# The decay sums move into a key bank, behind the first query transposes

### What does this kernel compute?

```python
for t in range(S):
    new_re = ar * S_re - ai * S_im        # ar, ai: a_re, a_im, magnitude capped at 0.999
    new_im = ar * S_im + ai * S_re
    S_re, S_im = (new_re + k[t] (x) v[t], new_im)
    y[:, :, t] = np.einsum('bhd,bhde->bhe', q[:, :, t], S_re)
...
x = (h * np.cos(h)) @ w_out               # h = y @ w_in
...
out[mask] = gate_w * eom * (np.maximum(x[mask] @ w1[e], 0.0) @ w2[e])   # for each expert e
```

### What does the change do?

The sums of tiles 0 and 1 stay in bank 0. From tile 2 on they go into `bank[KEYS[0]]` (bank 1, otherwise the transposed first key half's), directly behind the first query transposes of tile n, once that key half has been copied out. ScalarE takes the exponentials of tile n+2 behind its copies of tile n's keys and first query half, where it took those of tile n+1 at the head of the step. TensorE waits for the exponentials before it transposes the next tile's keys into the bank. The sums no longer wait for the wrapped phases; each phase sum does, as it still goes into bank 0.

```diff
@@ ScalarE: decays, step
-            nc.scalar.activation(eq[:, n % 2, :], bank[0][:, 0:M], ACT.Exp, scale=0.5)
-            nc.scalar.activation(ek[:, n % 2, :], bank[0][:, 0:M], ACT.Exp, scale=-0.5).then_inc(exps, 1)
+            sums = bank[0 if n < 2 else KEYS[0]][:, 0:M]
+            nc.scalar.activation(eq[:, n % 2, :], sums, ACT.Exp, scale=0.5)
+            nc.scalar.activation(ek[:, n % 2, :], sums, ACT.Exp, scale=-0.5).then_inc(exps, 1)
...
-            if n + 1 < NT:
-                decays(n + 1)
+            if n == 0:
+                decays(1)
             turning = at_tile == 1 and j + 1 < NG
             if not turning:
                 copy_k(n, 0)
             copy_k(n, 1)
             copy_q(n, 0)
+            if n + 2 < NT:
+                decays(n + 2)
@@ TensorE: phase, front_sums, and the loop over the tiles
             starts = n % C == 0
+            if n >= AHEAD:
+                pe.wait_ge(wrapped, n)
...
-            wait(pe, exps, n)
-            if n >= 2:
-                pe.wait_ge(wrapped, min(n + AHEAD - 1, NT))
-            mm(bank[0][:, 0:M], upto[:, :], tile(logd, n), start=True, stop=True).then_inc(front, 1)
+            if n < 2:
+                wait(pe, exps, n)
+                dst = bank[0]
+            else:
+                pe.wait_ge(kT_copied[0], n - 1)
+                dst = bank[KEYS[0]]
+            mm(dst[:, 0:M], upto[:, :], tile(logd, n), start=True, stop=True).then_inc(front, 1)
...
         for n in range(NT):
+            if n >= 1:
+                pe.wait_ge(exps, min(n + 2, NT))
             turn_keys(n, 0)
             turn_keys(n, 1)
             turn_queries(n, 0)
+            if n + 2 < NT:
+                front_sums(n + 2)
             if n % C < C - 1:
                 outer(n)
             if n > 0:
                 output(n - 1)
             turn_queries(n, 1)
             if n + AHEAD < NT:
-                pe.wait_ge(exps, n + 2)
+                wait(pe, exps, 2)
                 phase(n + AHEAD, bank[0][:, 0:M])
             score(n, 0)
             score(n, 1)
-            if n + 2 < NT:
-                front_sums(n + 2)
         output(NT - 1)
```

### What did one profiled run look like?

How to read it: one execution, slowest core, us unless ns; L and a number is a source line. 1 busy time by engine, 2 the same in 40 slices (tenths; PEclk the granted TensorE clock), 3 DMA queues, 4 the chain that set the end, 5 groups by cost and what they waited for, 6 DMA issues and landing times.

```text
span 1057.4 us, 22693 instructions
## 1 busy us (share of the span) xinstructions
PE 949.2 (90%) x7487; PEld 877.0 (83%) x7488; DVE 551.2 (52%) x952; ACT 570.9 (54%) x1054; POOL 257.4 (24%) x273
## 2 busy tenths in 40 slices
PE   0568888899799999999999999974799999999996
PEld 0357777788699999999999999974599999999995
DVE  4478888877675546564655565537122222322221
ACT  5677888776776666666666666640122222222221
POOL 0000000000054626262626262510122212221111
PEclk9889999999999999999999999985899999999998
DMA  9427766346366747473747374737787768770110
GB/s 172 66 49 113 115 114 108 54 83 184 117 200 219 238 138 244 133 254 121 246 132 247 130 245 134 251 109 237 248 264 246 245 193 261 250 245 30 39 39 2
DMA packets 209982, 172.26 MB, mean 163 GB/s; under 512 B 152583, under 2 KB 157762, under 8 KB 209536
## 3 DMA queue, kind: packets, MB, share of 16 engines
q1 hardware_dynamic: 202832, 160.01, 53.8%
q0 software_dynamic: 3968, 10.82, 3.2%
q10 hardware_dynamic: 3120, 0.59, 0.4%
HBM read 111.58 MB, written 61.18 MB: 163 GB/s over the span
## 4 chain that ended last, share of the span: by engine, by line
PE 76%; ACT 6%; DVE 5%; issue 5%; DMA 5%; SPq 1%; DVEq 0%; ACTq 0%; POOL 0%; POOLq 0%
PE bank L1586 19%; PE bank L1597 19%; PE bank L1726 12%; PE bank L1696 12%; DMA wexp<-expert_parts 3%; PE bank L1704 2%; PE bank L1550 2%; PE bank L1616 1%; PE bank L1490 1%; PE bank L1507 1%; PE bank L1497 1%; PE bank L1530 1%; PE bank L1672 1%; PE bank L1609 1%; DVE ai L1175 1%
## 5 line engine op out<-in xcount | busy, mean ns | idle before, releaser
L1404 DVE SCALAR_TENSOR_TENSOR rr<-bank,rr 128x384 f32<-128x384 f32 x128 | 71.4, 558 | 136.1 <-ACT rr L928 135.9
L1586 PE MATMUL bank<-x_hi,win_lo 128*128 (+1 forms) x384 | 132.9, 346 | 4.4 <-DVE range L1390 4.4
L995 ACT CAST hT_hi<-bank 128x512 fp32r<-128x512 f32 x62 | 33.3, 589 | 184.4 <-PE bank L1704 184.4
L661 POOL TENSOR_TENSOR ew_lo<-ew_raw,ew_hi 128x512 fp32r<-128x512 f32 x96 | 127.2, 1324 | 14.6 <-issue 6.8
L1597 PE MATMUL bank<-wout_hi,g_lo 128*128 128x384 f32 x384 | 128.8, 335 | 2.1 <-DVE g_lo L1409 2.1
L1586 PE MATMUL bank<-x_hi,win_hi 128*128 (+1 forms) x384 | 130.0, 339 | 0.0
L1586 PE MATMUL bank<-x_lo,win_hi 128*128 (+1 forms) x384 | 129.9, 338 | 0.0
L1597 PE MATMUL bank<-wout_hi,g_hi 128*128 128x384 f32 x384 | 128.7, 335 | 0.0
L1597 PE MATMUL bank<-wout_lo,g_hi 128*128 128x384 f32 x384 | 128.3, 334 | 0.0
L1726 PE MATMUL bank<-wexp,hT_hi 128*128 x496 | 126.6, 336 | 0.0
L659 POOL CAST ew_hi<-ew_raw 128x512 fp32r<-128x512 f32 x96 | 63.6, 663 | 251.8 <-DMA ew_raw<-in_moe_w 251.3
(11 more groups left out here) (193 smaller groups left out, 1941.0 us busy)
## 6 DMA issues: line engine op xcount, KB each, us to landing
wexp<-expert_parts SPq DMA_DIRECT2D x96, 512.0 KB, 4.7
ew_raw<-in_moe_w SPq DMA_DIRECT2D x96, 256.0 KB, 3.0
expert_parts<-ew_hi SPq DMA_DIRECT2D x96, 256.0 KB, 2.1
expert_parts<-ew_lo SPq DMA_DIRECT2D x96, 256.0 KB, 2.5
ar<-in_a_re SPq DMA_DIRECT2D x24, 192.0 KB, 4.6
qs<-in_q SPq DMA_DIRECT2D x24, 192.0 KB, 3.1
ks<-in_k SPq DMA_DIRECT2D x24, 192.0 KB, 4.0
vs<-in_v SPq DMA_DIRECT2D x24, 192.0 KB, 3.1
```

Of the source, the lines that this page charges most:

```text
L661: nc.gpsimd.tensor_tensor(ew_lo[:, i % PB, :], ew_raw[:, i % PB, :], ew_hi.bitcast(F32)[:, i % PB, :], ALU.subtract).then_inc(piece_split, 1)
L1404: nc.vector.scalar_tensor_tensor(out=r, in0=bank[f % HB][:, 0:GT], scalar=TURN, in1=r, op0=ALU.mult, op1=ALU.mult).then_inc(g_full, 1)
L1586: last = mm(bank[f % HB][:, 0:GT], w[:, kk, f * P:(f + 1) * P], x[:, bass.ds(g * G, G), kk, :], start=(m == 0), stop=(m == len(parts) - 1))
```

### How long did it take before?

| what | value |
|---|---|
| measured, median of 3 | 1061.16 us |
| the profiled execution's own time | 1059.47 us |
| its span | 1057.4 us |
| PE busy | 949.2 us (90%) |
| PEld busy | 877.0 us (83%) |
| DVE busy | 551.2 us (52%) |
| ACT busy | 570.9 us (54%) |
| POOL busy | 257.4 us (24%) |
| first and last start of a decay sum (L1490) | 34.7 and 255.5 us |

### What was predicted before the run?

The prediction took round trips between engines, with no engine full, to set the first stage's tile time. Six groups at 2.5 us more made 15 us on the kernel before, giving 1075 us, with 8 chances in 10 for 1054 to 1088.

### Did it help?

Change in run time: +2.7%.

The changed kernel takes 1086.02 us (median of 5, 1085.56 to 1093.32), the kernel before 1060.09 us (5 runs): a ratio of 1.0266, 95% interval 1.0222 to 1.0309, or 25.9 us more. First its page: busy time and share by engine.

The account below looks back on a forecast made before the run.

Parts of the forecast that it names:

- The removed wait for the wrapped phases: At tile ends in the first stage: 13.3 us over 160 us, worth about 16 us if nothing took its place; something does.
- The middle tile's sums wait for VectorE's copy: Tile preparing the angles: sums can't begin before about 125.7 us, where they began at 122.69; arctan some 2 us later.
- The next tile slips by 0.9 us: Tile after the angles: sums wait for ScalarE's copy behind its table load; outer products slip by about 0.9 us.
- The group's first tile gives 0.4 us back: Third tile counted in each group of three: 0.4 us given back, an estimate.
- Six groups at 2.5 us make 15: First stage, six groups of three tiles with an arctan: 2.5 us more each, 15 us; rest of the kernel unchanged.
- The way to the other side: VectorE, released from waiting for the exponentials, runs ahead; copies in time, removed wait gained whole: 1045 us; faster by over 1%: 0.17.

### Why the prediction had the direction right and the size too small

The main cause of the 25.9 us is the hold in the middle tile of each group of three: TensorE, in order, waits with the sums until VectorE has copied the first key half out of the bank that they now use, and that copy stands behind VectorE's masks and a log of 1.35 us. With the sums of the middle tiles alone put into the second key half's bank, which ScalarE empties early, the kernel took 1063.91 us instead of 1086.02 (1060.09 before the change).

- The removed wait for the wrapped phases gains nothing by itself. Right: it was 13.3 us over 160 us, and none of it shows as a gain. In the two tiles where ScalarE copies, a hold for that copy took its place (ten times, 10.9 us over the same 160 us); with the middle tiles' hold gone, the kernel is still 0.41% slower than before, and the first stage 1.5 us longer.
- The middle tile's sums wait for VectorE's copy and push the exponentials, the table load and the arctan back by some 2 us. The mechanism was right; this is the term that was too small, and the step that failed: 3.1 us more in the group whose trace was read tile by tile, 3.4 on average from the second group to the sixth. In the group read, the phase sums came 9.54 us after the scores instead of 6.81. I carried every duration over from before and did not ask what TensorE's clock would do behind a stand of about 3 us. It fell to a granted 0.52 (its lower level, 1.2 GHz of 2.4) for 6.6 us, and the sums went from 0.88 to 1.62 us, the phase sums from 0.88 to 1.22: 1.1 us together, which is what the forecast lacked in that tile. The Trainium skill, in "TensorE: Matmul & The Clock Gate", Part 1, says that the low clock is the default state and that activity releases it; this trace agrees, with 0.52 behind the stand and 1.00 in the 16 us after. With 11 matmuls in the hold, whose results nobody reads, the clock stayed at 1.00, that same tile was 1.85 us longer than before the change, close to the forecast's 2, and the kernel took 1077.78 us, 8.2 us less. In other middle tiles the hold was up to 3.8 us and not 2.7, so that even with the clock up the average was 2.5 us. Of the 8.2 us the middle tiles show only 2.6 in the traces; the most, 4.7, is in a later tile with a stand of its own that no run explains, so how the clock's part is spread stays open.
- The next tile slips by 0.9 us, since its sums wait for ScalarE's copy behind the table load. Nearly right: 1.1 us more in the group read, 1.2 on average, and 1.0 more where the middle tile's hold was taken away. The table load took 1.28 us, as the Trainium skill has it ("ScalarE: Activation LUTs", What ACT_TABLE_LOAD costs).
- The group's first tile gives 0.4 us back. Right on average by luck: 0.2 us less in the group read, up to 0.2 more in three others, and 2.4 less in one, where before the change the clock had fallen.
- Six groups at 2.5 us make 15. The count was right for the long holds: VectorE's copy holds TensorE seven times (20.4 us in all), but the seventh time, where no log stands ahead of the copy, only for 0.84 us. The sum per group was too small: 4.2 us on average from the second group to the sixth, 21.0 us in all. Outside it lies what the forecast did not have: the seventh group's last tile, 6.4 us longer in the trace.
- The way to the other side, VectorE running ahead so that the copy comes in time. It fell: VectorE did start its scaling without the old wait for the exponentials (8.5 us in six tiles before), but in the middle tile it was busy without a gap from the wrap to the copy, and afterwards stood 3.04 us for the rounded phases instead.

So the copy that the sums wait for, and its place on VectorE, decide, more than the place of the sums on TensorE. Moving VectorE's log behind the copy, and nothing else, took the kernel from 1086.02 to 1075.48 us. What the hold costs beside the clock goes over ScalarE: with those 11 matmuls in the hold, the phase sums began 0.10 us after the arctan's end in all six middle tiles that have one, and TensorE had stood 0.7 to 1.6 us before.

### What carries over to other kernels?

When a matmul is moved into a shared bank, look up which engine empties that bank in every variant of the step, and what stands ahead of the copy on that engine: the worst variant, here one tile in three, set the price. In an in-order queue a hold in the middle delays all behind it, where a wait at the end of a step may lie beside other engines' work: here 13.3 us of such waits went away without a net gain. And after adding a stand of some microseconds, price the matmuls behind it at the clock that the trace shows after such stands, not at the durations of the kernel before.

### What was unexpected in the hardware?

- In the changed kernel the clock fell behind a stand of 2.66 us that came after twelve transposes; with 2.62 us of matmuls in that place it did not. The Trainium skill says in "TensorE: Matmul & The Clock Gate", Part 4, that transposes don't count as activity for the clock in the way matmuls do; no run here separates the two.
- A stand of one length did not always bring the clock down. With VectorE's log moved behind the copy, two middle tiles stood equally long behind the same twelve transposes, and the sums behind the second took 1.37 us instead of 0.88:

```profile
98.66 0.88 PE L1498 MATMUL bank<-logd,upto 128*128 128x384 f32 x2 [2.58 <-DVE kT L1206]
...
217.10 1.37 PE L1498 MATMUL bank<-logd,upto 128*128 128x384 f32 x2 [2.59 <-DVE kT L1206]
```

- A float32 matmul of a 128x128 tile by 128 columns left two records, and 22 such matmuls took 5.08 us, 0.23 us each.
